# Expert stage, second layer: the high part of the hidden rows meets both parts of the weights in one 512-column product

### Which function is being tuned?

```python
def _moe_ref(x, expert_emb, tau, w1, w2):      # x: 12288 rows of 256; w1: 8 x 256 x 1024; w2: 8 x 1024 x 256
    ...
    expert_idx = np.argmax(logits, axis=1)
    gate_w = probs[np.arange(N), expert_idx]
    for e in range(E):
        mask = expert_idx == e
        h = np.maximum(x[mask] @ w1[e], 0.0)
        out[mask] = gate_w[mask, None] * (h @ w2[e])
```

### Which lines change?

The high part of the hidden rows now meets the high and the low weights in one product of 512 columns, whose halves land in the two halves of a PSUM bank: columns 0 to 255 take high with high, 256 to 511 high with low. Low with high is added to the first half in a product of 256 columns as before. ScalarE scales the first half into `yo`, and VectorE adds the scaled second half to it (`result_v`): for the first row group at the end of its step of the same block, for the second row group in the next block, ahead of the first `hidden_v`. The scatter and the next `down` wait for VectorE's addition (`m_y`), and VectorE waits for ScalarE (`m_ya`, new). VectorE's steps are unrolled for 20 blocks instead of 18 ahead of the loop.

```diff
@@ down(i, s), TensorE
-                w2_ = [we[s][:, k, DC * F:WS].rearrange("p (c d) -> p c d", c=FC) for k in range(2)]
+                w2_ = we[s][:, :, DC * F:WS].rearrange("p k (c d) -> p k c d", c=FC)
                 for j in range(HB):
                     for f in range(FC):
                         if j == 0 and f % 2 == 0:
                             pe.wait_ge(m_hl, i * (FC // 2) + (f // 2 + 1))
-                        last = mm3(ps[:, 4 + j, 0:D], lambda a: ht[:, a, f, j * P:(j + 1) * P],
-                                   lambda k: w2_[k][:, f, :], f == 0, f == FC - 1)
+                        mm(ps[:, 4 + j, :].rearrange("p (k d) -> p k d", k=2), ht[:, 0, f, j * P:(j + 1) * P],
+                           w2_[:, :, f, :], start=(f == 0), stop=False)
+                        last = mm(ps[:, 4 + j, 0:D], ht[:, 1, f, j * P:(j + 1) * P], w2_[:, 0, f, :],
+                                  start=False, stop=(f == FC - 1))
                     last.then_inc(m_down, 1)
@@ result(i, s, j), ScalarE
-                ins.then_inc(m_y, 1)
+                ins.then_inc(m_ya, 1)
@@ VectorE
+            def result_v(i, s, j):
+                dve.wait_ge(m_ya, i * HB + (j + 1))
+                v.scalar_tensor_tensor(yo[s][:, j, :], ps[:, 4 + j, D:2 * D], meta_of(i, s)[:, j, 0:1], yo[s][:, j, :],
+                                       ALU.mult, ALU.add).then_inc(m_y, 1)
+
@@ m_step(i, s), VectorE
                 if more:
                     rows_t(i + 1, 1 - s)
+                if not isinstance(i, int) or i > 0:
+                    result_v(i - 1, 1 - s, HB - 1)
                 hidden_v(i, 0)
...
                     w_low_part(i + 1, 1 - s, 2)
                     w_low_part(i + 1, 1 - s, 3)
+                result_v(i, s, 0)
...
-            pairs(dve, LEAD, NB, m_step)
+            pairs(dve, LEAD + 2, NB, m_step)
+            result_v(NB - 1, (NB - 1) % 2, HB - 1)
```

More of the change, by code:

```diff
@@ L348, in fft_moe_channel_mix @@
         m_down = sem("m_down")
+        m_ya = sem("m_ya")
         m_y = sem("m_y")
```

### What did one profiled run look like?

How to read it: one execution, slowest core, us unless ns; L and a number is a source line. 1 busy time by engine, 2 the same in 40 slices (tenths; PEclk the granted TensorE clock), 3 DMA queues, 4 the chain that set the end, 5 groups by cost and what they waited for, 6 DMA issues and landing times.

```text
span 1428.8 us, 27303 instructions
## 1 busy us (share of the span) xinstructions
PE 1397.3 (98%) x9048; PEld 1276.8 (89%) x9048; DVE 1088.5 (76%) x1815; ACT 872.4 (61%) x1687; POOL 253.0 (18%) x225
## 2 busy tenths in 40 slices
PE   8999999999999999999999979999999999999998
PEld 7988889999999999999999958888888888888886
DVE  5788887877777777777777568878787888878784
ACT  2665576666766666666666555656565656666563
POOL 2154657541411111111111100000000000000000
PEclk9999999999999999999999989999999999999999
DMA  8334488998757777777767223121221213131301
GB/s 245 87 101 131 145 260 281 305 336 276 226 189 236 227 224 220 220 222 227 235 223 241 75 45 59 31 52 36 42 46 32 56 29 59 29 59 29 59 15 30
DMA packets 208343, 201.49 MB, mean 141 GB/s; under 512 B 189641, under 2 KB 191543, under 8 KB 199672
## 3 DMA queue, kind: packets, MB, share of 16 engines
q1 hardware_dynamic: 197336, 175.18, 43.3%
q0 software_dynamic: 9888, 25.28, 5.3%
q10 hardware_dynamic: 1056, 0.26, 0.1%
HBM read 160.44 MB, written 42.06 MB: 142 GB/s over the span
## 4 chain that ended last, share of the span: by engine, by line
PE 93%; DVE 3%; DMA 2%; ACT 1%; issue 1%; SPq 0%; POOL 0%; ACTq 0%; POOLq 0%; DVEq 0%
PE ps L631 84%; PE ps L659 3%; PE ps L699 3%; PE ps L684 1%; PE ps L685 1%; DMA we_raw<-w_e 1%; DVE zu L1177 1%; DVE zv L1177 1%; DMA xin<-x 0%; ACT square L841 0%; DMA moe<-yo,meta 0%; DMA xm<-moe 0%; DVE we L1152 0%; ACT we L822 0%; PE ps L622 0%
## 5 line engine op out<-in xcount | busy, mean ns | idle before, releaser
L631 PE MATMUL ps<-x_split,w_split 128*128 128x512 f32 x1440 | 333.2, 391 | 11.3 <-DVE x_split L1297 11.3
L631 PEld LDWEIGHTS ps<-x_split,w_split 128*128 128x128 f32 x1440 | 272.2, 189 | 68.4 <-issue 11.5
L631 PE MATMUL ps<-we,ht 128*128 128x256 f32 x2640 | 326.1, 282 | 0.0
L631 PE MATMUL ps<-xgt,we 128*128 128x256 f32 x2640 | 322.2, 281 | 1.5 <-DVE xgt L1163 1.5
L631 PEld LDWEIGHTS ps<-we,ht 128*128 128x128 f32 x2640 | 320.7, 188 | 0.5 <-DVE ht L1233 0.3
L631 PEld LDWEIGHTS ps<-xgt,we 128*128 128x128 f32 x2640 | 317.0, 189 | 1.9 <-issue 1.9
L1152 DVE TENSOR_TENSOR we<-we_raw,we 128x1024 fp32r<-128x1024 f32 x220 | 264.3, 1222 | 14.6 <-ACT we L822 14.0
L631 PE MATMUL ps<-k_split,w_split 128*128 128x512 f32 x1152 | 265.0, 389 | 0.0
L1233 DVE SCALAR_TENSOR_TENSOR ht<-ps,ht 128x512 fp32r<-128x512 f32 x220 | 146.4, 686 | 144.5 <-ACT ht L883 144.5
L631 PEld LDWEIGHTS ps<-k_split,w_split 128*128 128x128 f32 x1152 | 216.2, 188 | 44.9
L822 ACT CAST we<-we_raw 128x1024 fp32r<-128x1024 f32 x220 | 225.4, 1049 | 0.4 <-DMA we_raw<-w_e 0.3
(11 more groups left out here) (131 smaller groups left out, 1082.9 us busy)
## 6 DMA issues: line engine op xcount, KB each, us to landing
we_raw<-w_e SPq DMA_DIRECT2D x55, 2048.0 KB, 8.3
xg<-rows SPq DMA_DIRECT2D x220, 64.0 KB
out<-yc SPq DMA_DIRECT2D x96, 128.0 KB, 2.7
xm<-moe SPq DMA_DIRECT2D x94, 128.0 KB, 2.8
xin<-x SPq DMA_DIRECT2D x15, 768.0 KB, 6.2
rows<-tailc SPq DMA_DIRECT2D x9, 258.0 KB
moe<-yo,meta POOLq DMA_INDIRECT x110, 4.1
rows<-xr,pos POOLq DMA_INDIRECT x96, 2.8
```

The costliest lines, as they stand in the source:

```text
L631: ins = mm(o, a(i), b_(k), start=first_ and n == 0, stop=last_ and n == 2)
```

### How long did it take before?

| | |
|---|---|
| time, median of 3 runs | 1431.73 us (1430.53 to 1431.88) |
| profiled execution: time, span | 1430.73 us, 1428.8 us |
| granted TensorE clock, mean share of full | 0.992 |
| PE busy | 1397.3 us (98%), 9048 products |
| PEld busy | 1276.8 us (89%) |
| DVE busy | 1088.5 us (76%), 1815 instructions |
| ACT busy | 872.4 us (61%) |
| POOL busy | 253.0 us (18%) |
| chain that ended last | PE 93%, DVE 3%, DMA 2%, ACT 1%, issue 1% |

### Faster or slower?

The kernel needs nearly the same time, 0.34% less.

| | |
|---|---|
| before | 1430.36 us median of 7 runs (1429.85 to 1431.88) |
| after | 1426.48 us median of 7 runs (1424.26 to 1426.93) |
| ratio | 0.9966, 95% interval 0.9956 to 0.9975 |
| profiled execution: time, span | 1426.63 us, 1424.8 us |

The change makes the kernel 3.9 us faster, 0.34%. The forecast was 9.9 us faster, from the 1431.7 us that three runs of the kernel before had shown.

A forecast was written before the change was run, and what follows sets the result against it. The prediction took TensorE to set the pace in the expert stage. From 1431.7 us it took 10.6 us for the wider products and added 0.8 us (0.5 stage end, 0.3 first blocks): 1421.9, stated as 1421.8 us, range 1419.8 to 1426.5.

The forecast's parts named there:

- TensorE sets the pace, and one long product in place of two short ones saves 12.1 ns: Expert stage, second layer: 237.8 ns for two short products against 225.7 ns for one long, 880 times, 10.6 us off.
- A moving operand in two separate stretches might give the saving back: Milder miss, second layer's wide product: two stretches of 256 give back the 12 ns, time near 1432.5 us; no own chance.
- An addition takes 0.42 us: VectorE, expert stage: 110 added operations of 128x256, estimated 0.42 us each, about 0.85 us in a block of 11.4 us.
- Their places look harmless: VectorE's additions in each block: they fit its idle stretch, 2.82 us before the first hidden half, without delaying hidden halves.
- The saving itself: Expert stage: 880 wide products take 10.6 us off the path, counted in full in the sum.
- 0.3 us for the first ten blocks: Start of the expert stage, where VectorE also does the routing: an allowance of another 0.3 us.
- 0.5 us at the end of the stage: End of the expert stage: the last addition lies on the path to the scatter, +0.5 us.
- The way to the slower side: Every block: additions delay VectorE's hidden halves, TensorE waits 55 x 0.66 us, +36 us, 1468 us; slower overall: chance 0.07.

### Why was the prediction right in direction and two and a half times too large?

The measured outcome is 3.9 us faster (1430.36 to 1426.48 us, ratio 0.9966, interval 0.9956 to 0.9975), against 9.9 us forecast. The main cause of the shortfall is a loop of waits outside the engines whose work was counted. VectorE's addition delays the scatter of a block's rows. SyncE, from block 20 on, issues the next weights only behind a load that waits for that scatter. The weights then come late for ScalarE's cast, VectorE's split and the low hidden halves. With the weights issued ahead of that load, and nothing else changed, the changed kernel took 1421.31 us, 5.2 us less, and each of its blocks from the fourth on took the undisturbed 11.24 us. The same reordering in the kernel before left it as it was (1429.90 us beside 1430.16 us).

The time that was forecast, 1421.8 us in a range of 1419.8 to 1426.5 us, was missed by 4.7 us, and that the measured 1426.48 us still lies in the range is luck. It does so by 0.02 us, and only because the kernel before measured 1.4 us less in seven runs than in the three that the forecast started from. The sum had no term for late weights.

Point by point:

- **TensorE sets the pace, and one long product in place of two short ones saves 12.1 ns, 10.6 us in all.** Right. Undisturbed blocks went from 11.453 to 11.24 us, 0.213 us for 16 such products, 13.3 ns each; over 54 distances that is 11.5 us. The Trainium skill, "TensorE: Matmul & The Clock Gate", section "Back-to-back issue gap", gives N/2.4 + 2.5 ns for an isolated gap between matmuls of N columns at 2.4 GHz. The stream of these kernels, at a granted clock of 1.00, agrees with its slope (225.7 - 118.9 = 106.8 ns for 256 more columns) and not with its fixed part, for which 118.9 ns at 256 columns leaves 12.2 ns; the measurement decides. The same section says that in a stream the weight loads share in the spacing, which no run here takes apart.
- **A moving operand in two separate stretches might give the saving back.** It did not. With the wide product alone and no addition, undisturbed blocks took the same 11.24 us and the kernel 1420.62 us.
- **An addition takes 0.42 us.** The additions took 0.48 us (median), so 0.96 us in a block instead of 0.85 us. That size had no effect on the time: with the weights issued ahead of the gates, the first addition of block 0 put behind the routing work and all additions kept, TensorE's blocks stayed at 11.24 us.
- **Their places look harmless, since VectorE idles 2.82 us before the first hidden half.** This is the step that failed. It looked only at what VectorE's additions might push aside in VectorE's own order, and for the steady blocks it was right there. It did not ask who waits for an addition. The scatter does; then, through a buffer of gates and the fixed order of SyncE's program, the weights of a later block do. Those weights had been landing with little to spare: in blocks 21 to 54 ScalarE's cast came 8.93 us after the issue in the median, for a load that took 8.19 us, and in the tightest blocks nothing was left. In the changed kernel the load was issued 0.75 us nearer to its use; the shorter block without additions took 0.23 us of lead, the additions on three products 0.50 us. The excess over undisturbed blocks, from block 19 on, was 5.7 us against 0.3 us before.
- **The saving itself was taken to be free of such effects.** It was not. The wide product without additions still had 2.4 us of excess in late blocks, as the shorter block alone leaves the weights less time. The additions alone, on the kernel with three products, had 1.4 us.
- **0.3 us for the first ten blocks, where VectorE also does the routing.** Mis-sized: 2.4 us, nearly all in the first two blocks. It was not the work that cost, but one wait. VectorE stood 1.93 us before its first addition, for a copy that ScalarE makes only behind ten squares, with the routing work queued up behind. With that addition put behind the routing work, on top of the reordered loads, the first three blocks fell from 38.4 to 36.1 us and the kernel from 1421.31 to 1418.69 us, of which 0.7 us may be the machine, since the kernel before measured beside it fell by as much.
- **0.5 us at the end of the stage.** About right: the idle time before the channel mix grew by 0.4 us, from 11.34 to 11.75 us.
- **The way to the slower side**, hidden halves delayed in every block, with 1468 us: late halves came up, but in 9 of the late blocks by 0.2 to 1.1 us and not in each by 0.66 us. The reason was the weights and not the additions standing ahead of the halves.

Which late block is stretched follows from when its next weights land: the nine stretched ones are the nine with the latest landings after their start. What stays open is why one load takes longer than another. For the blocks from 20 on they take 7.7 to 8.8 us in the changed kernel. Nor was the moved addition of block 0 run without the reordered loads.

### What carries over to other kernels?

When work is put between a result and its store, follow the store onward: who waits for its semaphore, what stands behind that wait in the same queue, and how much slack the transfer behind it has (issue to landing against issue to first use, in every block and not in one). An idle stretch on the engine that gets the work says nothing of this. And a wait placed in an engine's program holds everything behind it, so its place is to be checked in the first blocks too, where the other engines do extra work that the steady loop doesn't have.

### What did the runs show of the hardware that was not expected?

- A product whose 512 moving columns come as two separate stretches of 256 is as fast as the sum of the pitches says: pairs of one 512-column and one 256-column product start 0.35 us apart in undisturbed stretches, against 225.7 + 118.9 = 344.6 ns from the two pitches.
- With the weights issued ahead of the gates, the median landing of a scatter was 6.7 us in the changed kernel, against 4.1 us in the kernel before and in the one with the wide product alone; the traces know the landing of about half of the 110 scatters. The weights' own stayed at 8.2 us (8.3 us before). That the scatter now runs beside the 2 MB load is the likely reason and was not tested apart. It cost nothing: every block from the fourth on took 11.24 us.
